# An attention head's two value products joined into one block at its end, with two sets of transposed probabilities

### What does this kernel compute?

```python
def _attn_ref(q, k, v):                      # q, k, v: 2 x 8 x 1152 x 64, f32
    B, H, S, D = q.shape
    q_pool = q.reshape(B, H, S // 2, 2, D).mean(axis=3)
    scores = (1.0 / np.sqrt(D)) * np.matmul(q_pool, k.transpose(0, 1, 3, 2))
    scores = scores - np.max(scores, axis=-1, keepdims=True)
    attn = np.exp(scores)
    attn = attn / (np.sum(attn, axis=-1, keepdims=True) + 1e-09)
    return np.matmul(attn, v)
...
# x = attention output as 1152 rows of 512
# x = _moe_ref(x, ...): 8 experts, 512 -> 1024 -> 512, each row to its best expert, capacity 288
# out = _moe2_ref(x, ...): the same with 8 other experts, rows with x @ w_skip > 0 only, residual added
```

### What does the change do?

- `PT` has columns for both batches, and batch 1's value product has its own PSUM bank (`MISC`). For all heads but the last, both value products stand together at the end of the head, behind batch 1's transposes, and their outputs are copied there.
- The MID tile is copied into the middle columns in its natural order, so the second, shifted identity is dropped.
- In odd heads one transpose is moved behind the last score tile. The copies of the transposes are dealt differently between VectorE and ScalarE.
- First head: GpSimd makes the second half of the low part of batch 0's keys and VectorE the first; the first four tiles are scaled in one VectorE instruction each over three banks, which gives the tile's extreme directly.
- K and Q of head 1 are loaded before V of head 0.
- The load of one expert matrix waits for the last head's K and Q to be split, since the raw tiles were moved in SBUF.

```diff
@@ -113,7 +112,7 @@
         ltmp = sb_in(att, "ltmp", [P, H, NT * E])
         OT = sb_in(att, "OT", [P, B * BQ])
         probs = sb_in(att, "probs", [P, NT, S])
-        PT = sb_in(att, "PT", [P, KT_N, BQ + HALF])
+        PT = sb_in(att, "PT", [P, KT_N, B * BQ])
         zero = sb_in(att, "zero", [P, DM])
         back = sb_in(att, "back", [P, H, C72])
         nmax = sb_in(att, "nmax", [P, NT])
...
@@ -121,8 +120,8 @@
         den = sb_in(att, "den", [P, NT])
         den_eps = sb_in(att, "den_eps", [P, NT])
         rden = sb_in(att, "rden", [P, NT, 2])
-        kraw.append(sb_in(att, "kraw1", [P, B * S]))
-        qraw.append(sb_in(att, "qraw1", [P, 2, QC]))
+        kraw = [sb_in(att, f"kraw{i}", [P, B * S]) for i in range(2)]
+        qraw = [sb_in(att, f"qraw{i}", [P, 2, QC]) for i in range(2)]
         att.close()
 
 
...
@@ -230,7 +230,7 @@
         UNITS = B * H
         S_BANK, T_BANK, PV_BANK, MISC = 0, 3, 6, 7
         TURNS = 3 + 2 * KT_N
-        BY_DVE = (1, 2, 6, 9, 11, 14, 17, 20)
+        BY_DVE = (1, 2, 5, 8, 11, 14, 17, 20)
         N_DVE, N_ACT = len(BY_DVE), TURNS - len(BY_DVE)
         FIRST_ORDER = (3, 4, 5, 6, 7, 0, 1, 2) + tuple(range(8, TURNS))
         X_BANK, Y_BANK, HID_BANK, HT_BANK, JUNK_BANK = 0, 1, 2, 4, 6
...
@@ -281,19 +281,24 @@
         def turned_into(n):
 
             if n < 3:
-                return PT[:, 3 * n:3 * n + 3, :].rearrange("p j (s q) -> p j s q", q=HALF)[:, :, 0:BQ // HALF + 1:BQ // HALF, :]
-            return PT[:, (n - 3) % KT_N, HALF:BQ]
+                return PT[:, 3 * n:3 * n + 3, FULL * P:FULL * P + P]
+            b, j = divmod(n - 3, KT_N)
+            return PT[:, j, b * (BQ + HALF):b * (BQ + HALF) + FULL * P]
 
         def turned_from(place, n):
 
             if n < 3:
-                return bank(T_BANK + place % 3, 3 * P).rearrange("p (j s q) -> p j s q", s=2, q=HALF)
+                return bank(T_BANK + place % 3, 3 * P).rearrange("p (j q) -> p j q", q=P)
             return bank(T_BANK + place % 3)
 
+        def pv_bank(b):
+
+            return MISC if b else PV_BANK
+
         def output_half(b, half):
 
             at = b * BQ + half * (BQ // 2)
-            return OT[:, at:at + BQ // 2], psum[half * HALF:(half + 1) * HALF, PV_BANK, 0:BQ // 2]
+            return OT[:, at:at + BQ // 2], psum[half * HALF:(half + 1) * HALF, pv_bank(b), 0:BQ // 2]
 
         BACK_TILES = ((0, 2), (2, MID), (MID, MID + 3), (MID + 3, NT))
 
...
@@ -436,11 +441,12 @@
 
             for b in range(B):
                 load_first_rows(b)
+            load_kq(1, 1)
             load_v(0, 0)
-            load_kq(1, 1)
             load_v(1, 1)
             load_matrix(FIRST, 0, 0)
             sp.wait_ge(first_step[0], 3)
+            sp.wait_ge(first_low_keys, 1)
             sp.wait_ge(first_step[1], 3)
             for b in range(B):
                 sp.wait_ge(first_cut[b], 2)
...
@@ -477,8 +483,8 @@
             pair_loop(sp, 2, H // 2 - 2, next_loads)
             next_loads(H - 2, 0)
             next_loads(H - 1, 1, last=True)
+            sp.wait_ge(kq_cut, H - 1)
             load_matrix(FIRST, 0, 1)
-            sp.wait_ge(kq_cut, H - 1)
             load_matrix(FIRST, 0, 2)
             last_rows = token_rows(x_dram[0])
             for i, group in ((0, 2), (1, 3), (3, 3), (2, 4)):
...
@@ -544,14 +550,16 @@
                 pool.wait_ge(const_step, steps[0])
 
 
-            link(nc.gpsimd.memset(ident[:, 0:P], 0.0))
-            nc.gpsimd.affine_select(out=ident[:, 0:P], in_=ident[:, 0:P], pattern=[[-1, P]], compare_op=ALU.not_equal,
+            link(nc.gpsimd.memset(ident[:], 0.0))
+            nc.gpsimd.affine_select(out=ident[:], in_=ident[:], pattern=[[-1, P]], compare_op=ALU.not_equal,
                                     fill=1.0, base=0, channel_multiplier=1).then_inc(consts_ready, 1)
-            link(nc.gpsimd.memset(ident[:, P:P + HALF], 0.0))
-            nc.gpsimd.affine_select(out=ident[:, P:P + HALF], in_=ident[:, P:P + HALF], pattern=[[-1, HALF]],
-                                    compare_op=ALU.not_equal, fill=1.0, base=0, channel_multiplier=1).then_inc(halves_swapped, 1)
 
             low, up = slice(0, HALF), slice(HALF, P)
+            pool.wait_ge(consts_ready, 1)
+            pool.wait_ge(first_hi_ready, 1)
+            nc.gpsimd.tensor_tensor(KT[0][up, S // 2:S], kraw[0][low, S // 2:S], KT[0][low, S // 2:S].bitcast(F32),
+                                    ALU.subtract).then_inc(first_low_keys, 1)
+            pool.wait_ge(first_low_keys, 1)
             kcols, qcols = first_cols(1)
             pool.wait_ge(first_step[1], 2)
             nc.gpsimd.tensor_tensor(QT[0][low, 1, qcols], qraw[0][low, 0, qcols], QT[0][low, 0, qcols].bitcast(F32),
...
@@ -767,16 +775,18 @@
 
                 u = h * 2 + b
                 pe.wait_ge(v_loaded[par], 16 * (h // 2 + 1) if isinstance(h, int) else (h - par) * 8 + 16)
-                wait(pe, ot_low, u)
-                wait(pe, ot_high, u)
+                wait(pe, ot_low, u - 1)
+                wait(pe, ot_high, u - 1)
+                if b == 1 and not (isinstance(h, int) and h < H - 1):
+                    pe.wait_ge(x_written, groups_before(h, 2) if isinstance(h, int) else (h - par) * 2)
                 if b == 0:
                     for n in range(3):
                         pe.wait_ge(*copied_turn(h, n))
                 for j in range(KT_N):
                     pe.wait_ge(*copied_turn(h, turn_no(b, j)))
                     for half in range(2):
-                        q0 = (0 if b else HALF) + half * (BQ // 2)
-                        mm = pe.matmul(psum[half * HALF:(half + 1) * HALF, PV_BANK, 0:BQ // 2], V[par][:, b * KT_N + j, :],
+                        q0 = b * BQ + half * (BQ // 2)
+                        mm = pe.matmul(psum[half * HALF:(half + 1) * HALF, pv_bank(b), 0:BQ // 2], V[par][:, b * KT_N + j, :],
                                        PT[:, j, q0:q0 + BQ // 2], start=(j == 0), stop=(j == KT_N - 1),
                                        skip_group_check=True)
                 mm.then_inc(pv_done, 1)
...
@@ -788,9 +798,9 @@
                     pe.wait_ge(small_loaded, 64)
                 if back_bank(h, k) == MISC:
                     wait(pe, x_written, groups_before(h, k))
-                unit = h * 2 + (1 if t1 > MID else 0)
-                pe.wait_ge(ot_low, unit + 1)
-                pe.wait_ge(ot_high, unit + 1)
+                units = h * 2 + (1 if isinstance(h, int) and h == H - 1 and k < 2 else 2)
+                pe.wait_ge(ot_low, units)
+                pe.wait_ge(ot_high, units)
                 for n, t in enumerate(range(t0, t1)):
                     mm = pe.matmul(bank(back_bank(h, k))[:, n * 2 * C72:(n + 1) * 2 * C72], OT[:, t * P:(t + 1) * P],
                                    back[:, pair_of(h), :].rearrange("p x c -> p (x c)"), start=True, stop=True)
...
@@ -823,11 +833,13 @@
                         scores(h, par, MID + 2)
                         turn_tiles(0, h, 3, 6)
                         scores(h, par, MID + 3)
-                        turn_tiles(0, h, 6, 9)
+                        turn_tiles(0, h, 6, 8)
                         scores(h, par, MID + 4)
-
-                attend(0, h, par)
-                if not last:
+                        turn_tiles(0, h, 8, 9)
+
+                if last:
+                    attend(0, h, par)
+                else:
                     scores(h + 1, 1 - par, MID)
                 turn_tiles(1, h, 0, 3)
                 if not last:
...
@@ -844,6 +856,8 @@
                     turn_back(h, 0)
                     turn_tiles(1, h, 6, 9)
                     turn_back(h, 1)
+                if not last:
+                    attend(0, h, par)
                 attend(1, h, par)
 
             for m in range(2):
...
@@ -1061,7 +1075,10 @@
         @block.scalar
         def _(act):
             def exponentiate(h, t):
-                act.wait_ge(max_ready, position(h, t) + 1)
+                if isinstance(h, int) and h == 0 and t < MID:
+                    act.wait_ge(bank_read, thirds_before(h, t) + 3)
+                else:
+                    act.wait_ge(max_ready, position(h, t) + (1 - MID))
                 nc.scalar.activation(probs[:, t, :], probs[:, t, :], ACT.Exp, bias=nmax[:, t:t + 1], scale=-1.0,
                                      accum_out=den[:, t:t + 1]).then_inc(probs_ready, 1)
 
...
@@ -1091,27 +1108,27 @@
 
             def head(h, par, last=False):
                 if isinstance(h, int) and h == 0:
-                    copy_tiles(0, h, 0, 1)
+                    copy_tiles(0, h, 0, 1, 3)
                     exponentiate(h, MID)
-                    copy_tiles(0, h, 2)
+                    copy_tiles(0, h, 4)
                     exponentiate(h, MID + 1)
-                    copy_tiles(0, h, 4)
+                    copy_turned(h, 0)
                     exponentiate(h, MID + 2)
-                    copy_turned(h, 0)
                     safe_sums(0, h)
```

(42 more changed lines are left out.)

### What did one profiled run look like?

The page is one execution under the profiler, slowest core; times in us unless marked ns, Lnnn a source line. Parts: engine busy times, 40 slices in busy tenths (PEclk is TensorE's granted clock), DMA queues, the critical chain, the costliest instruction groups (busy, mean ns, idle before and its releaser), DMA issues.

```text
span 593.9 us, 12790 instructions
## 1 busy us (share of the span) xinstructions
PE 574.6 (97%) x3623; PEld 354.4 (60%) x3624; DVE 324.5 (55%) x1011; ACT 271.9 (46%) x448; POOL 184.7 (31%) x164
## 2 busy tenths in 40 slices
PE   8889999999999999998999999999999999999994
PEld 7768888888888888885333333333684333333333
DVE  6847676767676767664264864866674220411111
ACT  5747665766576757701444444442102444444410
POOL 3677727162726500001111221222212122222223
PEclk9989999999999999999999999999999999999998
DMA  8979914851460145016999698662758798841111
GB/s 198 295 170 266 214 41 100 179 120 40 99 139 0 40 118 206 0 43 244 421 361 382 243 387 298 239 269 62 286 193 291 244 317 321 327 157 45 46 53 63
DMA packets 37261, 111.59 MB, mean 188 GB/s; under 512 B 6036, under 2 KB 10644, under 8 KB 36160
## 3 DMA queue, kind: packets, MB, share of 16 engines
q1 hardware_dynamic: 33152, 99.01, 52.2%
q0 software_dynamic: 4080, 12.22, 6.0%
HBM read 102.66 MB, written 12.06 MB: 193 GB/s over the span
## 4 chain that ended last, share of the span: by engine, by line
PE 83%; DVE 4%; DMA 3%; POOL 3%; issue 3%; ACT 2%; SPq 1%; DVEq 1%; POOLq 0%; ACTq 0%
PE psum L949 41%; PE psum L732 12%; PE psum L779 11%; PE psum L746 10%; PE psum L936 4%; DMA qraw<-in_q_dram 2%; PE psum L795 2%; DVE wright L347 1%; PE psum L855 1%; ACT probs L1065 1%; POOL KT L362 1%; PE psum L951 1%; ACT PT L1071 1%; DMA xraw<-moe_in,idx_x 1%; POOL QT L368 0%
## 5 line engine op out<-in xcount | busy, mean ns | idle before, releaser
L949 PE MATMUL psum<-w1ring,XT 128*64 x304 | 134.5, 595 | 0.7 <-DVE wright L347 0.4
L949 PE MATMUL psum<-w2ring,HT 128*64 x336 | 133.7, 552 | 1.3 <-DVE wright L347 0.7
L951 PE MATMUL psum<-wright,XT 128*64 128x512 f32 x304 | 134.5, 595 | 0.0
L951 PE MATMUL psum<-wright,HT 128*64 128x512 f32 (+1 forms) x336 | 133.7, 552 | 0.0
L1224 DVE TENSOR_SCALAR_CACHE_REDUCE probs<-psum 128x384 f32<-128x384 f32 x216 | 109.5, 551 | 11.0 <-PE psum L732 9.3
L732 PE MATMUL psum<-KT,QT 128*128 128x384 f32 x480 | 103.5, 354 | 3.7 <-POOL QT L368 2.0
L949 PEld LDWEIGHTS psum<-w2ring,HT 128*64 128x64 f32 x336 | 45.9, 137 | 83.1 <-issue 79.1
L1065 ACT ACTIVATE probs<-probs,nmax 128x1152 f32<-128x1152 f32 x72 | 90.6, 1260 | 10.5 <-DVE nmax L1227 10.5
L949 PEld LDWEIGHTS psum<-w1ring,XT 128*64 128x64 f32 x304 | 40.1, 137 | 79.6 <-issue 79.6
L732 PEld LDWEIGHTS psum<-KT,QT 128*128 128x128 f32 x480 | 81.5, 191 | 8.6 <-issue 3.8
L746 PE MATMUL psum<-ident,probs 128*128 128x128 f32 x648 | 83.3, 274 | 1.4 <-ACT PT L1071 0.8
(11 more groups left out here) (158 smaller groups left out, 557.6 us busy)
## 6 DMA issues: line engine op xcount, KB each, us to landing
w1ring<-in_moe_w_dram SPq DMA_DIRECT2D x64, 512.0 KB, 7.0
w2ring<-in_moe_w_dram SPq DMA_DIRECT2D x64, 512.0 KB, 6.9
qraw<-in_q_dram SPq DMA_DIRECT2D x30, 288.0 KB, 10.8
kraw<-in_k_dram SPq DMA_DIRECT2D x14, 576.0 KB, 9.7
V<-in_v_dram SPq DMA_DIRECT2D x8, 576.0 KB, 4.3
moe_in<-zero SPq DMA_DIRECT2D x9, 256.0 KB, 3.1
wnext<-in_next_w_dram SPq DMA_DIRECT2D x1, 2304.0 KB, 17.3
out_dram<-moe_in SPq DMA_DIRECT2D x1, 2304.0 KB, 9.3
```

The costliest lines, as they stand in the source:

```text
L949: pe.matmul(psum[0:GRAIN, b, 0:width], lhs[:, c * P:c * P + GRAIN], left, start=first, stop=last, skip_group_check=True)
L951: return pe.matmul(psum[GRAIN:P, b, 0:width], lhs[:, c * P + GRAIN:(c + 1) * P], wright[k][:, cols], start=first, stop=last, skip_group_ch ...
```

### What were the times without the change?

| | before |
|---|---|
| median time, 3 runs | 596.1 us |
| time of the profiled execution | 595.71 us |
| its span | 593.9 us |
| TensorE (PE) busy | 574.6 us, 97% |
| VectorE (DVE) busy | 324.5 us, 55% |
| ScalarE (ACT) busy | 271.9 us, 46% |
| GpSimd (POOL) busy | 184.7 us, 31% |
| score matmuls, 480 | 103.5 us |
| transposes of the probabilities, 648 | 83.3 us |
| value matmuls, 576 | 73.4 us |

### What was predicted before the run?

It took TensorE to bound the kernel through the attention; joints -1.8, exponential waits +0.6, first-head wait +2.1 and slow products +0.3 summed to +1.2 us on 596.1, giving 597.3 us, range 593.5 to 601.5.

### Faster or slower?

Run time went up by 0.93%.

The changed kernel took 601.8 us (median of 8 runs, 598.89 to 603.49) against 595.9 us for the kernel before in the same comparison (median of 8, 593.87 to 597.69). The ratio is 1.0093, with a 95% interval of 1.0075 to 1.011: about 1% slower, clear of the scatter but small. A second comparison of the same two kernels gave 601.21 against 595.21 us, ratio 1.0113 (1.0097 to 1.013).

A forecast was written before the change was run, and what follows sets the result against it.

The forecast's parts named there:

- the right place and the right mechanism: First head: TensorE waits for GpSimd's preparation of head 1 and still owes the 4.5 us value block, +2.1 us.
- no change that counts: Whole kernel: time about the same, +1.2 us on 596.1; chance 0.64, against 0.14 faster and 0.22 slower.
- the sum: Whole kernel: -1.8 + 0.6 + 2.1 + 0.3 = +1.2 us on 596.1 us.
- The wait, forecast 4.7 us: First head: TensorE wants head 1's scores at about 29.5 us, GpSimd's preparation ends at about 34.2, so it waits 4.7 us.
- loading V later brings q in 2.4 us sooner: First head: q lands perhaps 2.4 us sooner, so head 1's preparation ends at about 34.2 us instead of 36.57.
- The slow products behind the wait: First head: twelve score products behind the wait, 3.79 us against 2.38 us, stay that slow or grow by 0.3 us.
- The joint in heads 1 to 6: From head 1 on: two value blocks of about 4.5 us become one of 9 us, about -1.8 us for six heads.
- One entry and one exit: Heads 1 to 6: each joint saves one entry into and one exit from a value block, an estimated 0.3 us.
- The wait for the exponential: Odd heads: turning the second batch waits for the last score tile's exponential, 0.2 us in three heads, +0.6 us.

The follow-up runs named there:

- the overlong filling: The changed kernel with 44 products of the identity, computing nothing used, in TensorE's long wait of the first head: 605.85 us, ratio 1.0165.

### Why was the prediction only partly right?

The prediction named the right place and the right mechanism and gave it too little time. It forecast 597.3 us and no change that counts, with a chance of 0.64. The kernel took 601.8 us, a ratio of 1.0093: slower, by an amount clear of the scatter and under 2%. That is still the outcome to which it gave 0.64, but the number is 0.3 us above the range of 593.5 to 601.5 us, and the loss is 5.9 us where the sum had 1.2 us.

**The main cause.** In the kernel before, TensorE did the first head's first value block (the product of batch 0's probabilities with V, 4.5 us) while GpSimd prepared K and Q of head 1. The change put the scores of head 1 ahead of that block, so TensorE stood still for 5.7 to 5.9 us and did the block afterwards. With the first head's blocks taken apart again, and nothing else, the changed kernel went from 601.8 to 593.3 us, ratio 0.9968 to the kernel before. With the blocks joined but GpSimd's preparation 4.6 us shorter (it left out most of the low part of head 1's keys, so the scores are not exact) it took 594.2 us.

**The wait, forecast 4.7 us, measured 5.7 and 5.9 us.** TensorE wanted head 1's scores at 29.4 us, as forecast (29.5). But the preparation ended at 35.0 and 35.3 us and not at 34.2: the estimate that loading V later brings q in 2.4 us sooner was too high. In the first profile of the changed kernel it brought 1.55 us, and in the second 1.24 us (20.75 against 21.99). That is a term mis-sized by about 1 us.

**The slow products behind the wait: the step that failed most.** In the profile of the kernel before, the twelve score products behind the wait took 3.79 us instead of 2.38 us. The prediction took that for a cost that both kernels always pay, and added 0.3 us. It read that off one profile. Another profile of the old kernel, identical but for 256 bytes of unused memory, had this:

```profile
36.67 2.35 PE L733 MATMUL psum<-KT,QT 128*128 128x384 f32 x12 [2.22 <-POOL QT L369]
```

The wait is 2.2 us, as good as the same, and the products are fast. The granted clock from 36 to 40 us was 1.00 there and 0.64 in the other profile. All four profiles of kernels with the joined first head and the full preparation, the wait not filled, had the products at 3.87 to 4.21 us. So the old kernel pays this in some executions and the changed one in every profile taken. The times on record say the same: of 60 executions of the old kernel, 26 had a granted clock of 0.990 to 0.994 over the whole execution, with a median of 596.15 us, and 34 had 0.995 to 0.999, with a median of 594.84 us; the two profiles had 0.994 (clock lost) and 0.997 (kept). The twelve executions of the changed kernel all had 0.988 to 0.993. This clock averages over other places too, so it sorts the executions only roughly. In the kernel with the wait filled by useless products it took 2.20 instead of 4.01 us to get through the twelve, and the kernel 598.2 instead of 601.2 us. The price of the clock is about 1.8 us. Against an execution of the old kernel that pays it too, the change adds almost nothing (3.70 against 3.58 us, forecast 0.3 us); against one that does not, all of it.

This is what the Trainium skill says in "TensorE: Matmul & The Clock Gate", section "What's actually happening": the clock depends on how busy the engine has been recently, it has two states, and when it changes varies from run to run. The traces agree: the granted clock averaged 0.72 of 2.4 GHz from 28 to 40 us with the wait idle, which mixes the two levels, and 1.00 with it filled; and of two executions of the old kernel with a 2 us wait one kept its clock and one did not.

**The joint in heads 1 to 6, forecast -1.8 + 0.6 = -1.2 us, measured +0.4 us.** The stretch did get 0.5 us shorter (180.10 to 179.58 us), but in a version with every head's blocks apart it took 179.26 us. What else the change does in these heads (copies dealt anew, a second set of transposes, a second bank, one transpose moved; not taken one by one) gained 0.8 us, and the joint gave 0.4 us back. One entry and one exit are worth 0.16 us together (8.88 us joined, 2 x 4.52 apart), and not 0.3 us. The prediction had counted 0.16 us for a score product and called what six or twelve of them took beyond that the price of the block. But such products take more anywhere: six take 1.13 us with no value block next to them (41.61 to 42.74 us in the kernel before), and twelve took 2.20 us with none before them (31.01 to 33.21 us in the kernel with the short preparation). The wait for the exponential was foreseen, 0.2 us each, but for the odd heads; it is the even ones that have it, 0.27 us each, since there ScalarE copies two sets of transposes first and then has the exponentials of the last two score tiles one behind the other, the second done at 98.43 us while TensorE waited for it until 98.65 us.

**The last head, not forecast, +0.7 us.** Batch 1's value product of the last head moved to the bank that the turn-backs use, and waited 0.92 us for VectorE to empty it. Back in the first bank the head was 1.0 us shorter in its profile (24.22 against 25.20 us); the medians of kernels with and without this mend (593.05 and 593.34 us, 593.35 and 593.03 us) do not show it. The prediction had no term for the last head, whose order of blocks did not change.

**Behind the attention.** The first pair of profiles showed 4.8 us more there. That was chance of one execution: a second profile of the same kernel had 336.9 us, inside the 336.1 to 337.5 us of the kernel before and ten variants; one more variant, that with the overlong filling, had 340.8 us. The 256 byte shift of the weight rings is not the cause, since the same shift in the old kernel changed nothing (ratio 1.0001, 0.9986 to 1.0016). Why an execution now and then has this 3 us wait for weights stays open, and so does whether it comes more often when the attention ends later.

**The sum over again, with measured terms.** From a profile of the old kernel with its clock kept (592.7 us) to the second profile of the changed one (598.3 us): first head +4.9, heads 1 to 6 -0.5, head 7 +0.7, the rest +0.5, together +5.6 us. The first head's +4.9 us are the block done behind the wait (+4.4), the earlier end of the preparation (-1.3) and the clock (+1.8); the prediction had +2.4 us for it. The medians differ by 5.9 and 6.0 us. Both profiled executions lie about 1 us below the median of their kernel, so that the two sums agree so well is in part luck. And the changed kernel's medians lie 8.5 and 7.9 us above that with the first head's blocks apart, of which the first stretch of the profiles has 5.9 and 6.5 us; the other 1.4 to 2.6 us stay open.

### What carries over to other kernels?

Before a block of work is moved, look at what it overlaps where it stands: 4.5 us of products that filled a wait were free, and behind it the same products cost 4.5 us, and the wait cost the clock besides. A cost read off one profile need not be in every execution: look at a second profile, and at the spread of the times, before it goes into both sides of a sum. A wait at the end of a chain (a load, then 14.6 us on one engine) can be shortened at the start of the chain; here two swapped loads in the old kernel alone gave 2.5 us, as much as the best version of the whole change. When a change bundles several ideas, run each alone: this one held a gain (the loads above all) that the joint in the first head more than consumed.

### What did the runs show of the hardware?

VectorE was slower beside GpSimd in the very place where the change had shared work between them. In the changed kernel GpSimd's part of batch 0's keys starts just before VectorE's subtraction on Q:

```profile
7.43 1.40 POOL L560 TENSOR_TENSOR KT<-kraw,KT 64x576 fp32r<-64x576 f32 x1 [5.91 <-ACT KT L1152]
7.57 1.94 DVE L1396 TENSOR_TENSOR QT<-qraw,QT 64x640 fp32r<-64x640 f32 x1
```

Before the change, with GpSimd idle:

```profile
7.68 0.82 DVE L1365 TENSOR_TENSOR QT<-qraw,QT 64x640 fp32r<-64x640 f32 x1
```

The same subtraction took 1.94 instead of 0.82 us, and it ended 0.68 us after GpSimd's (9.51 against 8.83). It is so in every profile: 1.93 to 1.96 us in the eleven of kernels where GpSimd has this part, 0.82 us in the three where it is idle. So the half of the keys' subtraction that VectorE was spared (0.75 instead of 1.35 us) was more than lost again, and the first scores start at 10.41 instead of 9.94 us. The Trainium skill has this in "SBUF — State Buffer", section "SBUF: two separate sides": the two engines share a pair of ports, which the instruction that starts first holds to its end when VectorE's has two inputs in SBUF and GpSimd's reads SBUF. The trace agrees with it in the times. No run took GpSimd's part out of the changed kernel and left the rest, and none looked at the ports, so that mechanism is argued and not shown; the slower subtraction cost nothing at the end, since head 1's K and Q were waited for anyway.
